# An attention and two-MLP kernel whose rare general path moves into each engine's own program

### Which function is being tuned?

```python
for t in range(S):                                     # attention, per batch and head; B, H, S, D = 4, 8, 768, 48
    cur = np.einsum('bhd,bhe->bhde', u[None] * kt, vt)
    y[:, :, t] = np.einsum('bhd,bhde->bhe', rt, state + cur)
    state = wt[:, :, :, None] * state + np.einsum('bhd,bhe->bhde', kt, vt)
...
h = x @ w_in                                           # first MLP: 3072 tokens, 384 -> 2048 -> 384
g = np.where(pos, h, np.where(neg, 0.0, (h + beta) ** 2 / (4.0 * beta)))
x = g @ w_out
...
h = x @ w_in                                           # second MLP, same sizes
g = h * (1.0 / (1.0 + np.exp(-1.702 * h)))
return g @ w_out
```

### What does the change do?

The engines' functions of `program` and `general_attention` are no longer put into blocks of their own. A small class collects them, and one block at the end calls them: each engine runs its part of the chunked program, waits for the flag, loads it and branches by itself, with the general path inside its own branch. Where the general path is taken, semaphores (`main_ended`, `attention_ended`) stand in for the ends of the former blocks. SyncE's wait for the stores of the chunked program moves behind its branch. The bodies of the functions are the same, but for indentation.

```diff
+class EnginePrograms:
+    def sync(self, f):
+        self.sp = f
...
 def program(chunked):
...
-            with nc.Block() as block:
+            block = EnginePrograms()
+            block.flag_set, block.stored, block.all_stored = flag_set, stored, 16 * (stores[-1] - 1 + KC)
...
-                    sp.wait_ge(stored, 16 * (stores[-1] - 1 + KC))
+                if not chunked:
+                    sp.wait_ge(stored, block.all_stored)
...
+            return block
...
-        program(chunked=True)
-
-        bad = nc.values_load(w_flag[0:1, 0:1], min_val=-P, max_val=0)
-        with nc.If(bad != 0):
-            general_attention()
-            program(chunked=False)
+        main, attention, plain = program(chunked=True), general_attention(), program(chunked=False)
+        flag_set, stored = main.flag_set, main.stored
+        main_ended = nc_sem("main_ended")
+        attention_ended = nc_sem("attention_ended")
+
+        with nc.Block() as block:
+            @block.sync
+            def _(sp):
+                main.sp(sp)
+                sp.wait_ge(flag_set, 1)
+                bad = sp.value_load(w_flag[0:1, 0:1], min_val=-P, max_val=0)
+                with sp.If(bad != 0):
+                    sp.wait_ge(stored, main.all_stored)
+                    sp.drain().then_inc(main_ended, 1)
+                    sp.wait_ge(main_ended, 5)
+                    attention.sp(sp)
+                    sp.drain().then_inc(attention_ended, 1)
+                    sp.wait_ge(attention_ended, 5)
+                    plain.sp(sp)
+                sp.wait_ge(stored, main.all_stored)
+
+            @block.tensor
+            def _(pe):
+                main.pe(pe)
+                pe.wait_ge(flag_set, 1)
+                bad = pe.value_load(w_flag[0:1, 0:1], min_val=-P, max_val=0)
+                with pe.If(bad != 0):
+                    pe.drain().then_inc(main_ended, 1)
+                    pe.wait_ge(main_ended, 5)
+                    attention.pe(pe)
+                    pe.drain().then_inc(attention_ended, 1)
+                    pe.wait_ge(attention_ended, 5)
+                    plain.pe(pe)
...
```

More of the change, by code:

```diff
@@ new lines, in _, with split_lo, keys, products @@
+            @block.gpsimd
+            def _(pool):
+                def split_lo(n):
+                    if chunked and n < FS:
+                        wait(pool, down_done, (raws - 1) * FS + n + 1)
+                    wait(pool, w_hi_done, n + 1)
+                    nc.gpsimd.tensor_tensor(w_lo[:, n % FS, :], w_raw[:, n % FS, :],
+                                            w_hi[:, n % FS, :].bitcast(F32), ALU.subtract).then_inc(w_lo_pool, 1)
+                def keys(c):
+                    wait_inputs(pool, c)
+                    wait(pool, aa_done, c - 1)
+                    wait(pool, tk_done, kept(c - 1))
+                    wait(pool, suffix_done, c + 1)
+                    nc.gpsimd.tensor_tensor(pairs(k_dec[c % 2][:, :]), pairs(part_k(c % 2)), after[:, :, 1:CW],
+                                            ALU.mult).then_inc(k_dec_done, 1)
+                def products(c):
+                    b = c % 2
+                    wait_v(pool, c)
+                    nc.gpsimd.tensor_tensor(part_rk(c), part_rk(c), vv[b][:, NT + DM:VW], ALU.mult).then_inc(rk_done, 1)
+                    wait(pool, u_loaded, 16)
+                    wait(pool, rk_done, c + 1)
+                    nc.gpsimd.tensor_tensor(part_rk(c), part_rk(c), u_nat, ALU.mult).then_inc(urk_done, 1)
+                due = by_step(("products", lambda c: FINISH[c - 1], range(2, CHUNKS)),
+                              ("keys", lambda c: between(c - 1, 0.6), range(2, CHUNKS)))
+                if chunked:
+                    nc.gpsimd.memset(seed[:, :, :], 0.0).then_inc(scan_consts, 1)
+                    nc.gpsimd.memset(restart[:, :, :], 0.0).then_inc(zeroed, 1)
+                    pool.wait_ge(zeroed, 1)
+                    nc.gpsimd.memset(restart[:, :, 0:1], 1.0).then_inc(scan_consts, 1)
+                    nc.gpsimd.memset(ident[:, :], 0.0).then_inc(zeroed, 1)
+                    nc.gpsimd.memset(before[:, :, :], 1.0).then_inc(zeroed, 1)
+                    pool.wait_ge(zeroed, 3)
+                    nc.gpsimd.affine_select(out=ident[:, :], in_=ident[:, :], compare_op=ALU.not_equal, fill=1.0,
+                                            base=0, pattern=[[-1, P]], channel_multiplier=1).then_inc(masks_made, 1)
+                    nc.gpsimd.affine_select(out=before[:, 0, :], in_=before[:, 0, :], compare_op=ALU.is_gt, fill=0.0,
+                                            base=0, pattern=[[1, C]], channel_multiplier=-1).then_inc(masks_made, 1)
+                    keys(0)
+                    products(0)
+                    keys(1)
+                    products(1)
+                for t in tiles:
+                    for f in range(FS):
+                        s = t.step(f)
+                        if chunked:
+                            for stage, c in due.get(s, ()):
+                                if stage == "products":
+                                    products(c)
+                                elif stage == "keys":
+                                    keys(c)
+                        for n in lo_slots.get(s, ()):
+                            if n in on_pool:
+                                split_lo(n)
@@ L866, in _ @@
-                @block.tensor
-                def _(pe):
-                    def transpose_keys(c):
-                        wait(pe, masks_made, 2)
-                        wait(pe, k_dec_done, c + 1)
-                        wait(pe, a_ready, c * H)
-                        for j in range(NJ):
-                            cols = slice(j * P, (j + 1) * P)
-                            last = nc.tensor.transpose(tk_bank(c)[:, cols], k_dec[c % 2][:, cols], ident[:, :])
-                        last.then_inc(tk_done, 1)
-                    def scores(c):
-                        b = c % 2
-                        wait(pe, r_dec_done, c + 1)
-                        wait(pe, k_dec_done, c + 1)
+                            wait(dve, down_done, s - 5)
@@ new lines, in set_flag @@
+                def set_flag():
+                    dve.wait_ge(w_summed, 1)
+                    nc.vector.tensor_copy(w_flag[:, :], x_ps[0][0:1, 0:1]).then_inc(flag_set, 1)
+                due = by_step(("state", lambda c: FINISH[c] + 1, [c for c in range(1, CHUNKS) if keeps(c)]),
+                              ("result_lo", lambda c: FINISH[c] + 1, range(raw_chunks, CHUNKS)),
+                              ("own", lambda c: between(c, 0.38), range(1, CHUNKS)),
+                              ("suffix", lambda c: between(c - 1, 0.38), range(2, CHUNKS)),
+                              ("scores", lambda c: between(c, 0.65), range(1, CHUNKS)),
+                              ("add_own", lambda c: between(c, 0.8), range(1, CHUNKS)),
+                              ("queries", lambda c: FINISH[c - 1], range(2, CHUNKS)))
@@ new lines, in _ @@
+                if chunked:
+                    nc.vector.memset(minus_one[:, :], -1.0).then_inc(biases, 1)
+                    nc.vector.memset(one_half[:, :], 0.5).then_inc(biases, 1)
+                    suffixes(0)
+                    queries(0)
+                    own_sums(0)
+                    scores(0)
+                    add_own(0)
+                    suffixes(1)
+                    next_state(0)
+                    queries(1)
+                else:
+                    split_x_lo(FIRST)
+                    for n in range(CPT):
+                        split_lo(n)
@@ new lines, in _ @@
+                for t in tiles:
+                    for f in range(FS):
+                        s = t.step(f)
+                        if f == 2 and t.index > raws:
+                            read_acc(tiles[t.index - 1])
+                        if chunked:
+                            for stage, c in due.get(s, ()):
+                                if stage == "result_lo":
+                                    result_lo(c)
+                                elif stage == "state":
+                                    next_state(c)
+                                elif stage == "suffix":
+                                    suffixes(c)
+                                elif stage == "scores":
+                                    scores(c)
+                                elif stage == "own":
+                                    own_sums(c)
+                                elif stage == "add_own":
+                                    add_own(c)
+                                elif stage == "queries":
+                                    queries(c)
+                        if f > 0 and not t.raw:
+                            low_part(s - 1, t, f - 1)
+                        elif t.index > raws:
+                            low_part(s - 1, tiles[t.index - 1], FS - 1)
+                        gate(s, t, f)
```

(252 more changed lines are left out.)

1041 lines of the change are left out of this document (406 added, 635 removed).

### What does the profiler show before the change?

One profiled execution on the slowest core, in us unless ns is written; L12 is line 12 of the kernel. 1 busy time (PEld: TensorE's weight loads), 2 busy tenths in 40 slices (PEclk: granted clock), 3 DMA queues, 4 the chain that ended last, 5 costly groups with the idle time before them and its releaser, 6 DMA issues.

```text
span 916.5 us, 14528 instructions
## 1 busy us (share of the span) xinstructions
PE 895.9 (98%) x5462; PEld 767.2 (84%) x5462; DVE 505.7 (55%) x894; ACT 419.1 (46%) x792; POOL 119.4 (13%) x99
## 2 busy tenths in 40 slices
PE   7799999999999999999999999999999999999996
PEld 4798999999999788888888888888888888888885
DVE  5999766776786766765355553343343333343332
ACT  3666645555555544554566632332332332333322
POOL 4534221111211221110011200000000000000000
PEclk9999999999999999999999999999999999999998
DMA  9642322323423422310053400200200200200001
GB/s 353 232 146 84 110 97 69 94 69 97 134 68 98 133 68 69 102 35 5 9 157 98 135 22 1 69 0 1 70 1 1 69 1 1 69 1 0 35 1 38
DMA packets 37533, 65.06 MB, mean 71 GB/s; under 512 B 2960, under 2 KB 26064, under 8 KB 37456
## 3 DMA queue, kind: packets, MB, share of 16 engines
q1 hardware_dynamic: 37456, 64.07, 21.3%
HBM read 52.36 MB, written 9.44 MB: 67 GB/s over the span
## 4 chain that ended last, share of the span: by engine, by line
PE 91%; DVE 1%; issue 0%; ACT 0%; DVEq 0%
PE acc L972 43%; PE hid L945 41%; PE att L888 2%; PE att L917 2%; PE att L904 1%; PE att L927 1%; PE att L874 1%; DVE w_raw_r L742 0%; DVE g_lo L774 0%; DVE att L698 0%; DVE act_r L764 0%; DVE suffix L663 0%; ACT squares L546 0%; DVE x_r L716 0%; ACT acc_out L648 0%
## 5 line engine op out<-in xcount | busy, mean ns | idle before, releaser
L945 PE MATMUL hid<-x_r,w_hi 128*128 128x512 f32 (+2 forms) x1248 | 357.5, 369 | 0.0
L945 PEld LDWEIGHTS hid<-x_r,w_hi 128*128 128x128 f32 x1248 | 229.0, 188 | 33.5
L972 PE MATMUL acc<-g_hi,w_hi 128*128 128x512 f32 (+2 forms) x624 | 236.2, 379 | 0.7 <-DVE g_lo L774 0.7
L972 PE MATMUL acc<-g_hi,w_raw_r 128*128 128x512 f32 (+2 forms) x624 | 230.3, 369 | 0.0
L972 PE MATMUL acc<-g_lo,w_hi 128*128 128x512 f32 (+2 forms) x624 | 230.1, 369 | 0.0
L945 PE MATMUL hid<-x_r,w_raw_r 128*128 128x512 f32 (+2 forms) x624 | 230.1, 369 | 0.0
L774 DVE TENSOR_TENSOR g_lo<-act_r,g_hi 128x512 fp32r<-128x512 f32 (+2 forms) x208 | 142.4, 685 | 67.7 <-PE acc L972 56.7
L575 ACT ACTIVATE g_hi<-act_r 128x512 fp32r<-128x512 f32 (+2 forms) x208 | 122.8, 590 | 115.3 <-DVE act_r L768 65.9
L768 DVE TENSOR_TENSOR act_r<-hid,act_r 128x512 f32<-128x512 f32 x96 | 66.4, 692 | 176.1 <-ACT act_r L601 176.1
L601 ACT ACTIVATE act_r<-hid 128x512 f32<-128x512 f32 x96 | 57.4, 598 | 189.7 <-PE hid L945 189.6
L596 ACT ACTIVATE act_c<-hid,one_half 128x384 f32<-128x384 f32 (+3 forms) x123 | 72.4, 588 | 156.6 <-PE hid L945 148.2
(11 more groups left out here) (76 smaller groups left out, 545.9 us busy)
## 6 DMA issues: line engine op xcount, KB each, us to landing
rkw<-in_rkw SPq DMA_DIRECT2D x23, 770.5 KB, 4.4
vv<-in_v SPq DMA_DIRECT2D x24, 640.0 KB, 4.1
w_raw<-in_weights SPq DMA_DIRECT2D x32, 384.0 KB, 5.7
x_scratch<-acc_out SPq DMA_DIRECT2D x24, 192.0 KB, 2.5
rkw<-x_scratch SPq DMA_DIRECT2D x24, 192.0 KB, 3.8
out<-acc_out SPq DMA_DIRECT2D x5, 768.0 KB, 3.7
x_r<-x_r SPq DMA_DIRECT2D x46, 48.0 KB, 2.3
out<-acc_out SPq DMA_DIRECT2D x3, 256.0 KB, 2.0
```

Source lines behind the costliest of these rows:

```text
L945: last = nc.tensor.matmul(h, w, x[:, kc, part, 0:t.width], start=kc == 0 and n == 0, stop=kc == KC - 1 and n == 2)
L972: last = nc.tensor.matmul(acc, w, g[:, f % WR, 0:t.width], start=f == 0 and n == 0, stop=f == FS - 1 and n == 2)
```

### How fast was the old version?

| | |
|---|---|
| median of 3 runs | 919.41 us (918.17 to 920.86) |
| profiled execution, its own time | 918.34 us |
| its span | 916.5 us |
| TensorE busy (PE) | 895.9 us, 98% |
| VectorE busy (DVE) | 505.7 us, 55% |
| ScalarE busy (ACT) | 419.1 us, 46% |
| GpSimd busy (POOL) | 119.4 us, 13% |
| granted TensorE clock, mean | 0.997 |

### Faster or slower?

Run time stayed within half a per cent, down by 0.16%.

The changed kernel takes 917.50 us (median of 20 executions, 914.99 to 919.84), the kernel before 919.15 us (20 executions, 917.81 to 920.86): a ratio of 0.9984, 95% interval 0.9978 to 0.9990. It is 1.65 us (0.18%) faster. The profiled execution took 917.37 us; its span is 915.6 us, against 916.5 us.

The account below looks back on a forecast made before the run. TensorE was taken to bound 98% of the span, so only its end could move: 910.0 + 4.2 + 0.3 gave 914.5 us, 2.0 us less. Taking 2.2 us from the 919.41 us median gave 917.2 us, range 915.3 to 918.8.

Parts of the forecast that it names:

- the 4.2 us between SyncE's branch and the end: End of span, 912.3 to 916.5 us before the change: kept in full as a bound, TensorE's share unknown.
- TensorE's load and branch lie under its last matmuls and the stores: TensorE's end: from its drain at 904.9 us, load 0.5 and branch 4.4 us end at 909.8 us, almost wholly hidden.
- SyncE is last, and its sum: End of span: SyncE branches last, at 910.0 us; 910.0 + 4.2 + 0.3 gives 914.5 us, 2.0 us less.
- The stores land under the jump: SyncE's end: its wait for the stores is met at 911.1 us, under its branch from 910.0 us.
- Only what follows the last matmul can move: Whole span: TensorE's matmul stream stays the same, so the last copy still ends at 908.82 us.
- the 0.3% to which I gave a chance of 0.60: Total time: within 0.3% (2.8 us) of the kernel before, chance 0.60; faster 0.33, slower 0.07.
- My earliest possible end, 912.5 us: End of span: at most it comes near 912.5 us, if TensorE's part of the 4.2 us is hidden too.
- The way to slower: Closing block fetched after the barrier: a second 4.4 us branch in series, span 918.9 us, time 921.8 us; slower 0.07.

Follow-up runs that it names:

- second profile: The changed kernel run once more, word for word, against the kernel before: 916.32 us, ratio 0.9977.
- second set: More rounds of the unedited changed kernel, 916.32 us, beside the kernel before, 918.67 us; the kernel before as its own control took 919.03 us.

### Why was the prediction right: SyncE's jump now runs while the last stores land?

**The main cause.** The gain is mainly that SyncE's jump over the general path (its taken branch, up to its next instruction) now runs while the last stores land, instead of after them. With SyncE's wait for the stores put back ahead of its flag load, and nothing else changed, the kernel took 918.90 us (ratio to the kernel before 1.0007), and the tail, the time from ScalarE's last copy out of the accumulators to the end of the span, was 7.6 us, against 7.7 us before the change and 5.4 us after it. Of the 2.3 us, 1.9 are the overlap: SyncE starts its flag load 0.4 us after the last copy, instead of coming through its wait for the stores 2.3 us after it. A shorter stretch behind SyncE's branch gives 0.6 us more (3.6 instead of 4.2), and a slower flag load takes 0.2 back. The single block and the early branches of the four other engines gave nothing by themselves. That SyncE's overlap needs them is argued and not shown: no run moved SyncE's branch alone.

**What the jump is.** The prediction kept the 4.2 us between SyncE's branch and the end as a bound, since the rows didn't say whose they were. They are the jump to a far target, which each of TensorE, VectorE, ScalarE and SyncE pays: 3.5 to 4.1 us from the branch to the next record in the kernel after. With the general attention and the second pass of the MLPs cut from the branch's body, all loads and branches kept, the kernel took 914.38 us and TensorE's branch 218 ns instead of 3,597 ns. This agrees with the Trainium skill, "Runtime: NRT & Kernel Launch", section "Instruction fetch mechanics": a taken branch whose target isn't in the pages the engine holds has to wait for a fetch of the target page by DMA. The trace agrees: with the long bodies the instruction queues moved 8 packets in the last 12 us, with the short bodies 1, and with no branch none. The Trainium skill's "Advanced Engine Details and Errata", "Control Flow Timing", gives a compare-and-branch about 108 ns; the records of the branches alone are 45 to 72 ns here on VectorE, ScalarE and SyncE, and these are the figures to go by. It's the wait behind them that counts.

**TensorE's load and branch lie under its last matmuls and the stores.** Right. Its sequencer reached the load at 906.3 us, 3.2 us before the matmuls ended, and was through its jump at 910.8 us; the block ended at 915.5 us.

**SyncE is last, and its sum.** SyncE was last, and the sum was right nearly term by term. Counted from the end of the last copy, I had 1.2 us to its branch, 4.2 us to the end of the jump and 0.3 us for the barrier, 5.7 us. It measured 1.4 (its load took 662 ns instead of 481), 3.6 and 0.4 us, in all 5.4 us; and 4.7 us in a second profile, where the jump took 2.9 us.

**The stores land under the jump.** Right, but with less room than I thought. I let them land 2.3 us after the last copy. With the far jumps of the other engines running at the same time, the last store took 3.1 us from issue to landing (3.7 us in the second profile), and 3.8 us with SyncE's wait put ahead; without far jumps beside it, 2.2 us. It stays hidden: it landed at about 913.3 us and the jump ended at 915.2 us. In the second profile only 0.6 us were left (914.8 and 915.4 us).

**Only what follows the last matmul can move.** This step missed in the profiled execution. The instructions ahead of it are the same, but the granted clock fell to half for 3.4 us, after TensorE had been idle for 2 of the 5 us between 40 and 45 us, and the last copy came 1.35 us later. The four profiled executions with this fall ended their last copy at 910.2 to 911.1 us, the four without it, two of them of the changed kernel with one edit, at 908.8 to 909.2 us. By their mean clock, executions of the kernel before have such falls too (8 of 19 in one set, 7 of 11 in another), though the same idle time was there in the profiled ones without a fall. This is where the measured difference wanders: 1.65 us in the first set, in which 16 of 20 executions of the changed kernel had a fall, and 2.35 us in the second (918.67 to 916.32 us), in which 3 of 9 had one. Without a fall the difference was 2.0 us in the second set.

**How near the number came.** Forecast were 917.2 us, 915.3 to 918.8, and measured 917.50. This nearness is in part luck. The sum gave 2.0 us, of which I made 2.2 without a reason, and took them from a median of three, 919.41 us, where that of 20 is 919.15. The tail then gained more than the sum (2.3 us), and as far as the mean clocks tell, the executions with a fall took part of it away. So 1.65 us was left, inside the 0.3% to which I gave a chance of 0.60. My earliest possible end, 912.5 us, was also not worked out from anything; by the 2.6 us tail of the kernel without branches it is 908.82 + 2.6 = 911.4 us.

**The way to slower**, a second long jump in series to the closing block, didn't come: 0.4 us stand between SyncE's arrival at the block's end (915.2 us) and the end of the span.

**What limited the gain.** Of the 7.7 us tail only 2.6 us are the landing stores and the closing barrier: that is the tail with no branches at all (914.90 us, ratio 0.9954). The rest, 5 us, is the flag's load, the branch and the far jump behind it, in series; the change takes off about half of it. With short bodies in the changed kernel, all loads and branches kept, the tail is 2.6 us too: what the change leaves is the far jump's doing. Taking the branch away from SyncE alone gives 916.38 us (ratio 0.9972), as ScalarE's jump, which starts only after the last copy, then ends last.

### What carries over to other kernels?

A taken branch over the long rare path costs this kernel 2.5 to 4.4 us on each of the four engines whose jump the traces show; place it where the engine would wait anyway, and put the wait for the last stores behind it. Find the engine whose jump begins last: the early branches of the others are worth nothing until that one is moved too. When an expected gain is 2 us in 900, measure the stretch that changed (last copy to end) and not the median alone, since here a fall of the clock elsewhere moved the total by nearly as much.

### What did the runs show of the hardware that I had not expected?

Far jumps slow output stores. The transfers to `out` from issue to landing, in the order: kernel before, after, after in its second profile, SyncE's wait ahead, short body.

```profile
DMA to landing us min/median/max: 2.0/2.0/2.2
```

```profile
DMA to landing us min/median/max: 2.0/2.5/3.1
```

```profile
DMA to landing us min/median/max: 2.0/2.5/3.7
```

```profile
DMA to landing us min/median/max: 2.0/2.5/3.8
```

```profile
DMA to landing us min/median/max: 2.0/2.1/2.2
```

With all branches kept and only the long body gone, the slowest of the three is back at 2.2 us: it was the far jumps that held it up. Those of the other engines are enough: with no branch on SyncE it was 3.2 us. The DMA view from 905 to 917 us shows instruction traffic beside the stores in the kernel after, hardly any with the short body, and the stores alone in the kernel with no branches (in this order; queue, kind: packets, MB, share of 16 engines):

```profile
q1 hardware_dynamic: 432, 0.79, 18.2%
q14 instruction: 6, 0.05, 1.2%
q8 instruction: 2, 0.03, 1.1%
```

```profile
q1 hardware_dynamic: 432, 0.79, 17.6%
q14 instruction: 1, 0.01, 0.2%
```

```profile
q1 hardware_dynamic: 432, 0.79, 17.6%
```

The other way round, SyncE's jump took 2.5 us (913.8 to 916.3 us) where it began after the stores had landed and the other engines' jumps were over, and 3.6 us where it began while the stores were landing. But that stores slow a jump isn't shown. In the second profile of the changed kernel the jump took only 2.9 us, although the last store landed 0.6 us before its end; and in the kernel before, where the stores had landed and all five engines jumped at once, TensorE's took 4.4 us.
